# Visits of left-over rows between the two halves of a slot's down layer

## What was changed

The visit is issued between the first and the second half of the down layer. The signal slot_done still follows the last down matmul, so it now comes behind the visit.

```diff
                 if t == 0:
                     down(4, 6)
                     pe.wait_ge(split, UNITS)
-                down(6 if t == 0 else 4, 8).then_inc(slot_done, 1)
                 if t in VISIT_IN:
                     left_visit(VISIT_IN[t])
+                down(6 if t == 0 else 4, 8).then_inc(slot_done, 1)
```

## The program it belongs to

```python
# N = 1536 tokens, D = 512, E = 8 experts, F = 1024, two experts for each token
for e in range(E):
    for k in range(2):
        mask = top2[:, k] == e
        if not mask.any():
            continue
        h = np.maximum(x[mask] @ w1[e], 0.0)
        out[mask] += top2_w[mask, k, None] * (h @ w2[e])
```

## Where the time went without the edit

| | |
|---|---|
| median of 3 runs | 747.78 us (746.89 to 749.56) |
| profiled execution | 746.54 us, span 744.6 us |
| PE busy | 733.8 us (99%) |
| DVE busy | 497.8 us (67%) |
| ACT busy | 288.4 us (39%) |
| chain that ended last | PE 91%, DVE 4%, ACT 2%, POOL 2% |
| PE, down matmuls (L1901) | x624, 155.9 us busy |
| PE, up matmuls (L1883) | x612, 153.0 us busy |
| PE, visits (L1868) | x256, 30.8 us busy |
| DVE, copy of y out of its bank (L1541) | x26, 692 ns each |
| HBM | 152 GB/s over the span |

### Its profile

One profiled execution on the slowest core, in us unless ns is written; L12 is line 12 of the kernel. 1 busy time (PEld: TensorE's weight loads), 2 busy tenths in 40 slices (PEclk: granted clock), 3 DMA queues, 4 the chain that ended last, 5 costly groups with the idle time before them and its releaser, 6 DMA issues.

```text
span 744.6 us, 13280 instructions
## 1 busy us (share of the span) xinstructions
PE 733.8 (99%) x4256; PEld 584.1 (78%) x4256; DVE 497.8 (67%) x925; ACT 288.4 (39%) x629; POOL 297.3 (40%) x298
## 2 busy tenths in 40 slices
PE   9999999999999999999999999999999999999997
PEld 6888877787777777777768768878888888888886
DVE  6889986554534445534534545589998888887877
ACT  7898722040400400404013042556555545444443
POOL 6799817774650651653709176902110110000000
PEclk9999999999999999999999999999999999999999
DMA  5896423767757667567959676301101010010001
GB/s 178 280 311 211 130 58 115 252 223 269 260 189 264 223 197 283 175 240 262 332 206 325 205 270 183 105 23 57 29 28 55 17 42 1 2 56 1 1 0 58
DMA packets 65140, 113.87 MB, mean 153 GB/s; under 512 B 20272, under 2 KB 22192, under 8 KB 65072
## 3 DMA queue, kind: packets, MB, share of 16 engines
q1 hardware_dynamic: 47280, 65.40, 25.7%
q10 hardware_dynamic: 13600, 33.96, 13.2%
q0 software_dynamic: 4192, 13.64, 6.0%
HBM read 98.82 MB, written 14.16 MB: 152 GB/s over the span
## 4 chain that ended last, share of the span: by engine, by line
PE 91%; DVE 4%; ACT 2%; POOL 2%; issue 1%; DMA 1%; POOLq 0%; ACTq 0%; DVEq 0%
PE bank L1901 18%; PE bank L1883 18%; PE bank L1964 16%; PE bank L1986 11%; PE bank L1991 6%; PE bank L1703 4%; PE bank L1868 4%; PE bank L1807 3%; PE bank L1670 3%; PE bank L1684 2%; PE bank L1715 2%; PE bank L1800 2%; POOL wgt L733 1%; PE bank L1956 1%; PE bank L1780 1%
## 5 line engine op out<-in xcount | busy, mean ns | idle before, releaser
L733 POOL TENSOR_TENSOR wgt<-stage,wgt 128x1024 f32 (+1 forms) x56 | 132.4, 2407 | 108.5 <-ACT wgt L937 105.8
L937 ACT ACTIVATE wgt<-stage 128x1024 f32 (+1 forms) x64 | 61.7, 1046 | 268.1 <-PE bank L1901 255.8
L1901 PE MATMUL bank<-wgt,hT 128*128 (+1 forms) x624 | 155.9, 399 | 0.0
L1883 PE MATMUL bank<-wgt,xT 128*128 (+1 forms) x612 | 153.0, 398 | 0.0
L1883 PEld LDWEIGHTS bank<-wgt,xT 128*128 128x128 f32 x612 | 111.7, 188 | 35.6 <-issue 13.4
L1964 PE MATMUL bank<-x2T,wgt 128*128 128x512 f32 (+1 forms) x588 | 138.2, 385 | 0.0
L1901 PEld LDWEIGHTS bank<-wgt,hT 128*128 128x128 f32 x624 | 113.4, 188 | 21.8
L1964 PEld LDWEIGHTS bank<-x2T,wgt 128*128 128x128 f32 x588 | 108.6, 188 | 22.2 <-issue 0.2
L1986 PE MATMUL bank<-wgt,gT 128*128 128x512 f32 x384 | 97.4, 392 | 1.3 <-ACT gT L1023 1.3
L1986 PEld LDWEIGHTS bank<-wgt,gT 128*128 128x128 f32 x384 | 71.2, 188 | 16.7 <-issue 2.1
L1516 DVE TENSOR_SCALAR h<-bank 128x512 f32<-128x512 f32 x52 | 36.0, 692 | 71.8 <-PE bank L1883 71.8
(11 more groups left out here) (259 smaller groups left out, 1063.2 us busy)
## 6 DMA issues: line engine op xcount, KB each, us to landing
raw<-in_moe_w SPq DMA_DIRECT2D x128, 256.0 KB, 6.0
stage<-in_moe_w ACTq DMA_DIRECT2D x48, 512.0 KB, 5.3
stage<-in_moe_w SPq DMA_DIRECT2D x16, 512.0 KB, 4.9
y_dram<-y_sb SPq DMA_DIRECT2D x26, 256.0 KB, 3.6
stage<-in_moe_w_in ACTq DMA_DIRECT2D x8, 512.0 KB, 5.1
stage<-in_moe_w_out ACTq DMA_DIRECT2D x8, 512.0 KB, 5.1
v_in<-in_v SPq DMA_DIRECT2D x8, 384.0 KB
out<-o_sb SPq DMA_DIRECT2D x11, 256.0 KB, 2.4
```

What stands on the lines that cost most here:

```text
L733: nc.gpsimd.tensor_tensor(cols(parity, 1, u * UNIT, UNIT), stage[:, u, :], cols(parity, 0, u * UNIT, UNIT).bitcast(fp32), ALU.subtract).th ...
L937: nc.scalar.activation(cols(parity, 0, u * UNIT, UNIT), stage[:, u, :], ACT.Copy).then_inc(rounded, 1)
L1883: ins = T.matmul(HA[half][:], xT[:, a, c, :], cols(par, b, c * F + half * 512, 512), start=c == 0 and n == 0, stop=c == NC - 1 and n == 2)
L1901: ins = T.matmul(bank[5][:], hT[:, a, c, :], cols(par, b, NC * UNIT + c * DM, DM), start=c == 0 and n == 0, stop=c == F // P - 1 and n == 2)
```

## Measured

Run time went up by 3.4%.

The changed kernel takes 772.31 us (median of 4 runs, 770.42 to 775.18) beside 747.34 us for the kernel before: ratio 1.0336, 95% interval 1.031 to 1.0362. That is 25 us slower, where 6 us slower had been predicted with 762 us as the upper end of its range. The profiled execution has a span of 769.9 us (744.6 before).

What follows compares the result with a forecast made beforehand. PE was taken to set the time where the change acts, so only its gaps count: -13.4 + 2 + 9 + 10 = +7.6 us, taken as +6 because some loads land early, giving 754 us, 8 in 10 between 745 and 762.

Steps and rivals of the forecast that it cites:

- both losses: Around the moved visit: six visits wait for DVE's last copy, 9 us; visits in successive slots wait for raw weights, 10 us.
- a gain of 11.4 us: At the start of the slot behind each visit: 13.4 us of idle weight loads would hide, less 2 us for new gaps.
- After each visit 13.4 us in all are lost to register loads, and behind twelve long matmuls they hide: Next slot's first weight load idles 0.84 us after each of 16 visits, read as exposed register loads; hiding them gives minus 13.4 us.
- 2 for new gaps: Behind the moved visit: perhaps 2 us of new small PE gaps, set against the 13.4 us gain.
- Six visits stall 1.5 us each on DVE, 9 us: Visits 0, 2, 6 of each group: PE would arrive at 215.9, DVE's last copy ends at 217.4; 1.5 us each, 9 together.
- Raw loads start 6.0 us after the visit instead of 1.3: SyncE's next raw loads follow visit, half a down layer, copy and store of y: about 6.0 us after visit start, today 1.3.
- The visits in successive slots pay about 1.3 us each, 10 us in all: Eleven visits in successive slots wait about 1.3 us for raw weights; eight not stalled on DVE pay in full, about 10 us.
- Visits that stall on DVE hide most of their wait for the weights: Three of the eleven visits in successive slots also stall on DVE and hide most of the 1.3 us wait for raw weights.
- If the raw loads land in time and the gap goes, 743 us: Strongest rival: no raw waits, whole gap gone, -13.4 + 9 = -4.4, 743.4 us; faster by over 0.3% had chance 0.20.

## Looking back

### Why the prediction had the direction right and the size wrong

The kernel became 25 us slower (747.3 to 772.3 us), and it was predicted to become 6 us slower. A visit is a group of 16 matmuls on left-over rows inside 16 of the 26 slots of 128 rows, with weights that SyncE loads into the two buffers of `raw`. The main cause is that these loads start too late once the visit is moved forward by half a down layer: they are issued behind the store of y, and so start 6.1 us after the visit that frees the buffers, where it had been 1.3 us. Of these 4.8 us 2.9 are the visit that now comes sooner in its slot, and 1.9 the store that comes later. With the loads alone put ahead of the store the kernel took 759.0 us, 13.3 us less. The second cause is the copy of left_xT or left_hT on DVE, 1.4 to 1.55 us late in six visits; with this alone mended the time fell by only 3.5 us, since the visits then waited longer for their weights. With both mended it took 749.7 us and its slots lasted 294.7 us, as before the change (294.8 us). The direction was right because both losses were foreseen; the size was not, because a gain of 11.4 us that does not exist had been set against them, and because the waits for weights were larger.

Point by point:

- "After each visit 13.4 us in all are lost to register loads, and behind twelve long matmuls they hide": this step failed, and it accounts for the largest part of the miss. The sum had minus 11.4 us for it (13.4 less 2 for new gaps); the trace gives about minus 0.7 us for all slots beyond the two losses. The row was one of weight loads that stood idle, not of matmuls. The idle time is still there in the changed kernel (13.8 us in 16 pieces, now ahead of the second half of the down layer), so it follows the visit. It has nothing to do with the register loads: with each visit cut in two there were 32 such gaps, 15 with a register load in them and 17 without, and all lasted 0.84 us. Cutting each visit in two doubled the idle time of weight loads to 26.8 us and cost 0.32 us for each additional change. The 0.84 us therefore belong to the change from quarter-width to full-width weights, and the visit's last matmuls run during most of it. The sum could have been checked before: a slot with a visit lasted 14.42 us and slot 3, with no visit in it or ahead of it, 12.29 us, so a visit adds 2.13 us; its four rounds, 0.44 us apart, fill 1.76 us of that, so at most 0.4 us could be lost at each, 6 us in all.
- The Trainium skill, "TensorEngine Tiling (Array Packing)", Key Properties, states that a change of tiling mode drains TensorE. The traces agree as to the weight loads: each of the 16 changes back from 128x32 to 128x128 weights shows 0.84 us in which no weight load runs, wherever the visit stands. They put the time that is lost at 0.32 us for a change there and back, since the last matmuls of the visit, which had to be done anyway, run in the rest.
- "Six visits stall 1.5 us each on DVE, 9 us": right. Measured are 1.4 to 1.55 us, 8.8 us together. The operations ahead of the copy (two for hT, two for the next slot's xT, 0.69 us each) end as they did before, and the visit comes to meet them.
- "Raw loads start 6.0 us after the visit instead of 1.3": right, measured 6.1 us.
- "The visits in successive slots pay about 1.3 us each, 10 us in all": right in kind, too small; this is the second step that failed in size. Seven of the eleven visits have 15.0 us more. The usual burst of eight loads was sized well: 9.8 us from the first request to the last landing had been taken, and visits 1, 3 and 9, with 10.3 to 10.7 us, have 1.2 to 1.5 us more than before. But the bursts range from 8.4 us (visits 4 and 7, which wait for nothing) to 12.6 us: visits 6, 11, 12 and 15, with 11.1 to 12.6 us, have 1.6, 4.8, 2.7 and 1.9 us more. Of the 4.8 us of visit 11, 1.6 us are no wait: after 3.1 us without work PE ran for 3.4 us at a granted clock of 0.50 (1.2 GHz). The other traffic had been left out of the estimate. The loads of visit 11 are asked for from 377.76 us on, while ACT's queue still brings experts' weights and POOL gathers rows, and the DMA engines are full. The rates of the changed kernel between 375 and 392 us, in 40 slices of 0.425 us:

```profile
GB/s 125 48 0 0 0 0 67 154 34 120 381 410 410 405 400 410 414 400 410 400 414 395 386 390 386 419 376 376 395 419 342 400 414 309 34 0 0 0 0 0
```

- Some 24 slices at about 400 GB/s are 4 MB, and the visit's own weights are 2 MB. In the whole window SyncE's queue moves 2.4 MB (with the store of y), ACT's 1.1 MB and POOL's 0.8 MB. The second half of the visit's weights is there at 390.24 us, 12.5 us after the first request. That the other traffic makes this burst longer is read from the trace; no run took that traffic away. The Trainium skill, "DMA: Bandwidth & Descriptors", Specifications, gives 435 GB/s as the ceiling of the fabric and about 358 GB/s as the limit of HBM for a core. Most slices lie between the two, at 376 to 419 GB/s: below the ceiling, but above the limit for HBM, which this trace, with one core running, doesn't show.
- "Visits that stall on DVE hide most of their wait for the weights": right for two of three. Visits 10 and 14 hid it, but visit 6 paid both, 1.4 and 1.6 us, since the first half of its weights was there and the second was not.
- "If the raw loads land in time and the gap goes, 743 us": the loads can be made to land in time, but the gap doesn't go. With early loads, an early copy and the visit in the middle, 749.7 us were measured; the same edits with the visit at the end gave 749.3 us. So nothing was to be won at this place. (The 743.4 us of that rival also leave out the 2 us for new gaps that stood in the main sum.)

Outside the sum, the clock was granted at half for 3.4 us ahead of all visits in the profiled execution of the changed kernel, which costs 1.6 us and has nothing to do with the visit's place as far as the traces show.

What stays open: early loads and an early copy cost about 2 us in the kernel before, where they mend nothing. In part the early loads do it, as the store of y then stands behind them: PE waited 1.2 us once for a copy held up by that store. The rest is a wait of PE at the start of the dense layer, 1.2 us longer there and 2.3 us longer with the visit in the middle. It goes with one DVE operation that ends only when POOL's multiplications end. It also appears with the visits cut in two, without either edit; why POOL runs later there was not sought.

### What to carry to other kernels

Before counting an engine's idle rows as a gain, compare the length of the whole stage with and without the work in question, and take for it a stage that doesn't stand right behind such work either: of 0.84 us of idle weight loads only 0.32 us were time of the kernel, and the new place didn't give them back. When work moves ahead in a stage, list what it needs and who delivers it, and also what its end releases: here the move left 4.8 us less for the refill of a double buffer, 2.9 us because the buffer is needed sooner in the slot and 1.9 us because its refill stood behind a store, in a queue, that came later. Size such a wait by the spread of the time from the first request to the landing of the whole burst, with the traffic of the other queues (8.4 to 12.6 us here), and not by one usual value. A refill put ahead of a store isn't free either: the store, and who waits for it, gets later.

### What the runs showed of the hardware that was not expected

Quarter-width matmuls (four weights of 32 columns, each into a quarter of a bank) followed by full-width ones leave 0.84 us without a weight load, the same with and without a register load in that time, but an additional change there and back costs PE only 0.32 us.

Loads of 256 KB and 512 KB and gathered rows, from three queues together, keep the DMA engines at about 400 GB/s for 10 us. A burst of eight loads of 256 KB, issued about 0.5 us apart, took from 8.4 to 12.6 us in the changed kernel from its first request to its last landing.

The clock was granted at half for 3.4 us (1.2 GHz) right after PE had waited 3.1 us for weights; behind the waits of 0.8 to 1.8 us in the same trace it stayed at 2.4 GHz. A wait of 2.80 us at the start of the dense layer fell together with such a stretch in the kernel with the early loads alone (from 495.4 us on), and with none in the kernel with both edits. The stretch at 104.06 us of the changed kernel came while PE had been at work for 2.6 us behind a gap of 0.64 us; the kernel before has the same gap and kept the full clock.

A DVE operation on 128x512 elements that takes 0.43 us elsewhere took 2.1 to 4.4 us beside a run of POOL multiplications, and ended 0.28 to 0.29 us after their end in all seven traces.
